# Attention with its heads alternated, blocks of the first token chunk between its pairs, and inputs in a ring of four

## The diff under test

- In `scores` and `back` the two heads alternate for each block. Their tails' scores share one bank, and the tail of the values is one matmul over both heads (`tail_probs`). The output has one bank instead of two, so `back(u)` waits for the copy of unit u-1.
- Tables `SLOT_A` and `SLOT_B` put 16 halves (gate and value of blocks 0 to 7 of chunk 0) into the iterations of units 4 to 15: one between `scores` and `states` of each, another behind `back` of units 5, 8, 11 and 14. Blocks 8 to 11 follow attention.
- Chunk 0 lies in batch 0, so its input is rounded straight from the attention output's bank: ACT writes `x_hi`, DVE `x_lo` (`first_x_rest`), and `back` of units 1 to 4 waits for that too. It is no longer loaded.
- `decay_k` and `decay_q` go from DVE to POOL. The weights' rounding goes from POOL to ACT (`weight_round`), by block, and the rests stay on POOL (`weight_rest`). All weight loads are issued by SP, between those of the units.
- Inputs use a ring of four places, loops are written out, the decay tables come in pieces by pair.
- The 8 DMAs that fill `rows` now read a DRAM table (`pads`), start after the last sigmoid of chunk 0 instead of its second, and POOL waits for them ahead of the first scatter.
- At the end POOL reads the count ahead of the last indirect DMA, and SP waits for that DMA instead of POOL.

```diff
+        qk_in = [r.place(f"qk_in{i}", [P, 2, S]) for i, r in enumerate((a, a, a, spare))]
...
+        RING = [0, 1, 2, 3] * 3 + [0, 1, 2, 0]
...
+        FIRST_HALF, EARLY = 4, 8
+        halves = [(g, f) for f in range(EARLY) for g in ("gate", "val")]
+        SLOT_A, SLOT_B = {}, {}
+        for u in range(FIRST_HALF, UNITS):
+            SLOT_A[u] = halves.pop(0)
+            if u in (5, 8, 11, 14):
+                SLOT_B[u] = halves.pop(0)
...
+            def load_unit(u):
+                b, hp, r = u // NP_, u % NP_, RING[u]
+                if TURN[u]:
+                    last = max(x for x in range(u) if RING[x] == r)
+                    sp.wait_ge(attn_ready, last + 1)
...
+            load_unit(0)
             sp.dma_start(k_decay_sb[:, :], k_decay).then_inc(const_in["k_decay"], 16)
...
+            load_decay(0)
+            sp.dma_start(tail_decay_sb[:, :, :], tail_decay).then_inc(const_in["tail_decay"], 16)
             sp.dma_start(cst[:, :], consts[:, 0:C_IOTA]).then_inc(const_in["cst"], 16)
...
+            load_unit(1)
+            load_decay(1)
+            load_unit(2)
+            load_decay(2)
+            load_weight(0, 0)
+            load_unit(3)
...
+            for u in range(10, 15):
+                load_unit(u)
+            load_weight(3, 0)
+            load_weight(3, 1)
+            load_unit(15)
...
+            def scores(u):
+                pe.wait_ge(qk_dma[RING[u]], 32 * TURN[u] + 32)
+                if u:
+                    pe.wait_ge(probs_ready, u)
+                for c in range(NBLK + 1):
+                    for h in range(2):
+                        mm = score(u, h, c)
+                mm.then_inc(score_ready, 1)
...
+            def back(u):
...
+                pe.wait_ge(probs_ready, u + 1)
+                if u:
+                    pe.wait_ge(attn_copied, u)
+                    pe.wait_ge(x0_lo_ready, min(u, NP_))
+                for c in range(NBLK):
+                    t = slice(P * c, P * c + P)
+                    for h in range(2):
+                        rows_ = slice(DH * h, DH * h + DH)
+                        pe.matmul(ATTN[rows_, t], kv_in[r][:, NBLK + c, rows_], probs[i][h][:, t],
                                   start=(c == 0), stop=False, skip_group_check=True)
...
+            for u in range(UNITS):
+                if u + 1 < UNITS:
+                    scores(u + 1)
+                half_of_first(SLOT_A.get(u))
+                if u + 1 < UNITS:
+                    states(u + 1)
+                back(u)
+                half_of_first(SLOT_B.get(u))
+            for f in range(EARLY, FB):
+                first_gate(f)
+                first_val(f)
...
+                if b == 0:
+                    act.copy(x_hi[:, hp, :], bank[1][:, 0:CH])
+                act.copy(xo[i][:, at:NBLK * P], bank[1][:, at:NBLK * P])
+                act.copy(xo[i][:, NBLK * P:S], bank[3][:, 0:TAIL]).then_inc(attn_copied, 1)
...
+            def first_x_rest(hp):
+                dve.wait_ge(attn_copied, hp + 1)
+                tt(x_lo[:, hp, :], bank[1][:, 0:CH], x_hi[:, hp, :].bitcast(F32), ALU.subtract).then_inc(x0_lo_ready, 1)
...
+            REST_AFTER = {4: (0,), 5: (1,), 6: (2,), 7: (3,), 8: (4,), 9: (5,), 10: (6,), 11: (7,), 12: (8,), 15: (9,)}
+            decay_k(0)
+            decay_q(0)
+            for u in range(1, UNITS):
+                decay_k(u)
+                decay_q(u)
+                for f in REST_AFTER.get(u, ()):
+                    weight_rest(f)
...
+            pool.wait_ge(sig_ready, FB)
             for e in range(E):
                 pool.dma_start(rows[e * REGION:e * REGION + FULL, :].rearrange("(n p) c -> p n c", p=P),
-                               yt[:, 2, :].rearrange("p (a c) -> p a c", a=1).to_broadcast([P, TE, ROW])
+                               pads.rearrange("p (a c) -> p a c", a=1).to_broadcast([P, TE, ROW])
                                ).then_inc(prefilled[e], 16)
...
+                if n == TILES - 1:
+                    n_over = over_count(pool)
                 pool.wait_ge(yc_copied, n + 1)
...
+                if n < TILES - 1:
+                    pool.wait_ge(added, 16 * n + 16)
+                    pool.sem_inc(rows_added, 1)
```

More of the change, by code:

```diff
@@ L64, in constants @@
     k_decay = gamma[None] ** (P - np.arange(P))[:, None]
+    tail_decay = decay[0:TAIL, :, 0:TAIL].reshape(TAIL, NP_, 2, TAIL).transpose(2, 0, 1, 3).reshape(P, NP_, TAIL)
     c = np.zeros((P, C_ALL))
@@ L321, in program @@
         UNITS = B * NP_
-        FILLS = 1 + NP_ + 4
-        AHEAD, DMA_AHEAD = 2, 16
+        RING = [0, 1, 2, 3] * 3 + [0, 1, 2, 0]
+        TURN = [RING[:u].count(RING[u]) for u in range(UNITS)]
+        FIRST_HALF, EARLY = 4, 8
[5 more added lines that the diff above has]
+                SLOT_B[u] = halves.pop(0)
+        assert not halves
         block = ctx.enter_context(nc.Block())
@@ L369, in _ @@
             sp.dma_start(noise_sb[:, :, :], noise).then_inc(small_in[2], 16)
-            with sp.Fori(0, B - 2) as b:
-                for hp in range(NP_):
-                    next_unit(b, hp)
+            load_unit(8)
+            load_weight(2, 0)
+            load_unit(9)
+            load_weight(2, 1)
+            for u in range(10, 15):
[3 more added lines that the diff above has]
+            load_unit(15)
             def load_x(c):
@@ L544, in _ @@
-            pe.wait_ge(fill_set, FILLS)
-            front(0, 0, first=True)
-            with pe.Fori(0, B - 1) as b:
-                for hp in range(NP_):
-                    front(b + (hp + 1) // NP_, (hp + 1) % NP_)
-                    back(b, hp)
+                for c in range(1, NBLK + 1):
+                    t = slice(P * c, min(P * c + P, S))
+                    o = ATTN[:, t] if c < NBLK else ATTN_TAIL[:, 0:TAIL]
+                    mm = pe.matmul(o, state[i][:, c - 1, :], qd[i][:, P * c - P:min(P * c, S - P)],
+                                   start=False, stop=True, skip_group_check=True)
@@ L612, in mlp @@
-                if first:
-                    pe.wait_ge(attn_copied, AHEAD + UNITS)
-                    pe.wait_ge(wo_lo_ready, 4)
+                    pe.wait_ge(sig_ready, FB * prev + FB + f - 1)
+                    gate(f)
+                    pe.wait_ge(h_ready, FB * prev + FB + f - 1)
+                    val(f)
+                    if f == 0:
+                        turn_y(prev, 2)
+                    if f == 1:
+                        logits(prev, 2)
+                    if f == 6:
+                        positions(prev)
@@ L615, in mlp, with output @@
+                output(c, turn_first)
+            def output(c, turn_first=False, first=False):
                 for j in range(TJ):
@@ L619, in mlp @@
                     for f in range(FB):
+                        if first and j == 0 and f % 3 == 0:
+                            pe.wait_ge(wo_lo_ready, f // 3 + 1)
                         if j == 0:
@@ L633, in mlp @@
                     mm.then_inc(y_ready, 1)
-            for hp in range(NP_):
-                if hp + 1 < NP_:
-                    front(B - 1, hp + 1)
-                else:
-                    pe.wait_ge(x_lo_ready, 1)
-                    pe.wait_ge(weight_step, 4)
-                    pe.wait_ge(probs_ready, 2 * UNITS - 1)
-                    gate(0, 0)
-                back(B - 1, hp)
+            scores(0)
+            pe.wait_ge(fill_set, 1)
+            states(0)
+            for u in range(UNITS):
[9 more added lines that the diff above has]
+                first_val(f)
             pe.wait_ge(small_in[0], 16)
@@ L647, in _ @@
             pe.wait_ge(const_in["cst"], 16)
-            mlp(0, None)
+            output(0, first=True)
             with pe.Fori(0, NCH - 2) as c:
@@ L804, in y_copy @@
             def y_copy(c, j):
-                if j == 2 and isinstance(c, int) and c == 0:
-                    for e in range(E):
-                        act.wait_ge(prefilled[e], 16)
                 for k in (2 * j, 2 * j + 1):
@@ L999, in decay_scores @@
-            def decay_scores(b, hp, first=False):
-                i, u = hp % 2, NP_ * b + hp
-                const_here(first, "decay")
+            def decay_scores(u):
+                i, hp = u % 2, u % NP_
+                if u == 0:
+                    dve.wait_ge(const_in["tail_decay"], 16)
+                if u < NP_:
+                    dve.wait_ge(decay_in[hp], 16)
+                dve.wait_ge(score_ready, u + 1)
+                if u >= 2:
+                    dve.wait_ge(attn_ready, u - 1)
@@ L1193, in _ @@
             dve.wait_ge(small_in[2], 16)
-            mlp(0, None)
+            for f in range(EARLY, FB):
+                first_product(f)
+                if f == EARLY + 1:
+                    wo_rest(0)
+                if f == EARLY + 2:
+                    wo_rest(1)
+                    wo_rest(2)
+            wo_rest(3)
+            h_rest(0, FB - 1)
+            x_rest(1)
             with dve.Fori(0, NCH - 2) as c:
```

486 lines of the change are left out of this document (228 added, 258 removed).

## The program it belongs to

```
def _attn_ref(q, k, v):                      # (4, 8, 576, 64) each
    scores = scale * np.matmul(q, k.transpose(0, 1, 3, 2))
    gamma = 1.0 - 2.0 ** (-5.0 - np.arange(H, dtype=np.float32))
    Dmat = np.where(rel >= 0, gamma[:, None, None] ** rel[None, :, :], 0.0)
    return np.matmul(scores * Dmat[None, :, :, :], v)

def _moe_ref(x, w_gate, w_val, w_out):       # x: 2304 x 512, hidden 1536
    gate = 1.0 / (1.0 + np.exp(-(x @ w_gate)))
    return gate * (x @ w_val) @ w_out
...
    # _moe2_ref: a router picks 2 of 8 experts for each token
    for e in range(E):
        for k in range(2):
            h = np.maximum(x[mask] @ w1[e], 0.0)
            out[mask] += top2_w[mask, k, None] * (h @ w2[e])
```

## Baseline

| | |
|---|---|
| median of 3 runs | 1066.78 us (1066.11 to 1066.83) |
| profiled execution: its own time | 1067.01 us |
| its span, first to last instruction | 1065.2 us |
| TensorE clock, mean granted share | 0.995 |
| PE busy | 1041.7 us |
| DVE, ACT, POOL busy | 390.7, 326.6, 160.1 us |
| DMA | 120.89 MB |

### One profiled run, no edit

The page is one execution under the profiler, slowest core; times in us unless marked ns, Lnnn a source line. Parts: engine busy times, 40 slices in busy tenths (PEclk is TensorE's granted clock), DMA queues, the critical chain, the costliest instruction groups (busy, mean ns, idle before and its releaser), DMA issues.

```text
span 1065.2 us, 15860 instructions
## 1 busy us (share of the span) xinstructions
PE 1041.7 (98%) x6300; PEld 963.0 (90%) x6300; DVE 390.7 (37%) x981; ACT 326.6 (31%) x547; POOL 160.1 (15%) x118
## 2 busy tenths in 40 slices
PE   7999999999999999999999999999999999999994
PEld 7999998998998998998998889899898989898983
DVE  5898331231230330330333536435252434343310
ACT  0111331421421421521423433434242424333320
POOL 1332720020020020020020311110202010111111
PEclk9999999999999999999999999999999999999997
DMA  9896696010010010020026237272716254442412
GB/s 301 277 306 212 224 367 224 1 60 30 0 60 29 0 64 25 0 76 13 1 93 235 91 60 218 72 225 61 222 25 179 70 149 109 132 127 40 109 16 35
DMA packets 53605, 120.89 MB, mean 113 GB/s; under 512 B 6128, under 2 KB 10480, under 8 KB 53552
## 3 DMA queue, kind: packets, MB, share of 16 engines
q1 hardware_dynamic: 37152, 73.59, 20.8%
q0 software_dynamic: 14096, 41.84, 15.1%
q10 hardware_dynamic: 2304, 4.72, 1.1%
HBM read 77.76 MB, written 42.38 MB: 113 GB/s over the span
## 4 chain that ended last, share of the span: by engine, by line
PE 94%; DMA 3%; DVE 1%; issue 1%; ACT 0%; SPq 0%; POOL 0%; DVEq 0%; POOLq 0%; ACTq 0%
PE bank L476 27%; PE bank L478 27%; PE bank L477 27%; PE bank L496 3%; PE bank L525 2%; PE bank L663 2%; PE bank L567 1%; PE bank L538 1%; DMA result<-y_out,idx 1%; PE bank L509 1%; DMA w_raw<-w 1%; PE bank L498 1%; PE bank L559 1%; DMA xT_scratch<-xo 1%; DMA k_in<-kT 1%
## 5 line engine op out<-in xcount | busy, mean ns | idle before, releaser
L971 DVE TENSOR_TENSOR h_raw<-bank,sig 128x384 f32<-128x384 f32 x72 | 40.1, 558 | 254.5 <-PE bank L478 254.5
L1401 POOL DMA_INDIRECT result<-y_out,idx x40 | 62.2, 1555 | 386.3 <-ACT y_out L900 279.7
L476 PE MATMUL bank<-x_hi,wg_hi 128*128 128x384 f32 x288 | 97.6, 339 | 0.0
L476 PE MATMUL bank<-x_hi,wv_hi 128*128 128x384 f32 x288 | 96.4, 335 | 1.0 <-DVE h_raw L971 1.0
L1386 POOL DMA_INDIRECT rows_scratch<-yt,slot_i x36 | 38.6, 1071 | 390.1 <-DVE slot_i L1126 380.9
L478 PE MATMUL bank<-x_hi,wg_lo 128*128 128x384 f32 x288 | 96.3, 335 | 0.0
L477 PE MATMUL bank<-x_lo,wg_hi 128*128 128x384 f32 x288 | 96.3, 334 | 0.0
L478 PE MATMUL bank<-x_hi,wv_lo 128*128 128x384 f32 x288 | 96.3, 334 | 0.0
L477 PE MATMUL bank<-x_lo,wv_hi 128*128 128x384 f32 x288 | 96.2, 334 | 0.0
L476 PE MATMUL bank<-wo_hi,h_hi 128*128 128x512 f32 x216 | 86.7, 401 | 0.0
L836 ACT ACTIVATE sig<-bank 128x384 f32<-128x384 f32 x72 | 35.4, 492 | 165.5 <-PE bank L478 165.5
(11 more groups left out here) (167 smaller groups left out, 2150.3 us busy)
## 6 DMA issues: line engine op xcount, KB each, us to landing
w_in<-w SPq DMA_DIRECT2D x16, 1024.0 KB, 6.2
w_raw<-w SPq DMA_DIRECT2D x32, 512.0 KB, 7.8
rows_scratch<-yt POOLq DMA_DIRECT2D x8, 1290.0 KB, 16.8
row_in<-rows_scratch SPq DMA_DIRECT2D x40, 258.0 KB, 2.8
result<-zeros POOLq DMA_DIRECT2D x1, 4864.0 KB, 42.0
q_in<-qT SPq DMA_DIRECT2D x16, 288.0 KB, 3.4
k_in<-kT SPq DMA_DIRECT2D x16, 288.0 KB, 4.2
xT_scratch<-xo ACTq DMA_DIRECT2D x16, 288.0 KB, 5.2
```

What stands on the lines that cost most here:

```text
L476: pe.matmul(o, a_hi, b_hi, start=first, stop=False)
L971: return dve.tensor_tensor(o, a, b, op)
L1401: pool.indirect_dma_start(out, bass.IndirectOffsetOnAxis(ap=idx[:, n:n + 1], axis=0), y_out[n % 3][:, :], None, compute_op=ALU.add,).then_ ...
```

## Expected

PE, busy 98%, was taken to bound the kernel. From 1067.0 us, 28.3 (attention and chunk 0) and 0.5 (the end) left 1038.2, or 1038.0 against the median of 1066.78; range 1026 to 1054, the forecast case's own 1030 to 1046.

## On the chip

The kernel now needs 2.8% less time.

The changed kernel takes 1037.57 us (median of 4 runs, 1037.08 to 1038.39) against 1066.8 us: a ratio of 0.972, 95% interval 0.9704 to 0.9735, 29.2 us faster. The forecast was 1038.0.

What follows compares the result with a forecast made beforehand.

Steps and rivals of the forecast that it cites:

- Bound: Whole kernel: PE, busy 98% of the span, bounds it, so PE's work and the gaps in it count.
- Heads that alternate: Attention units: alternating heads cut scores 2.68 to 1.34 us, values with tail 1.79 to 1.14, a unit 6.03 to 4.04.
- the open point: Scores of two heads on different array rows: no row showed such pairs; 1.34 us taken, bounds 2.68 and 1.0.
- Seams: Halves put between scores and states in 12 iterations, and alternating tails: 0.10 us a seam, 2 us in all, bounds 1 and 5.
- Start: Units 0 to 3: unit 0 ends near 19.7 us, then 4.4 a unit, so iteration u=4 begins at 32.9.
- DVE, POOL, ACT: Work beside PE per iteration in units 4 to 15: DVE some 4 us, POOL 4.5 (bounds 2.6 and 7.2), ACT 3.0.
- Moved DMAs: Fills of `rows`, started near chunk 0's first output matmul: cost nothing, and gain nothing, as they were hidden before.
- Output of chunk 0: First output matmul of chunk 0 starts at 131.5 us instead of 159.80, 28.3 us earlier.
- The end: After the last scatter: count read ahead of it and branch saved, -0.5 us, bounds +1 and -3.

Runs made afterwards that it cites:

- e8_halves_behind_back: The changed kernel with every half of chunk 0 behind the product with the states (`back`) instead of between scores and states: 1036.55 us.

## Looking back

### Why the prediction was right, and where two errors cancelled

- **Bound.** Right: PE was the bound, and what left it is what was gained. Giving scores, values and the end back one at a time costs 16.7 + 6.9 + 4.1 = 27.7 of the 29.2 us. These prices are no parts of a sum: taking the halves out from between the pairs costs 12.3 more, and the alternation alone gave 8.4, since each needs the cover of the other.
- **Heads that alternate.** 1.35 us for the scores (1.34 said), 0.52 for the states (0.52), 0.97 + 0.28 = 1.25 for values and tail (1.14 said). The step that took the values down by half was too large: they fell by a third. It had priced a matmul that does not alternate by the product with the states, 130 ns a record, but that one uses the whole array. The values took 1.46 us for 16 records head after head, 91 ns, and 61 ns alternating, which is the rate of the states (33 ns for half the columns). The product with the states was 0.98 (1.04). A unit is 4.10 us instead of 4.04. That two heads on different *rows* overlap was the open point, and no row of before had it.
- **Seams.** Mis-sized: 2 us, from 0.10 for each of 12 places and some for the tails. A half between scores and states took 2.31 us, 0.23 more than its 2.08 (57.74 to 58.02 and 59.78 to 60.05 are each 0.10 above the 0.17 between others). A half behind `back` took 50.00 - 46.87 less the 0.98 of the product, 2.15, so 0.07 more. That makes 12 x 0.23 + 4 x 0.07 = 3.0 us, and iterations of 6.4 and 8.56 instead of 6.1 and 8.2. With the unit's 0.06 in each of twelve units, these are the 1.7 us by which units 4 to 15 were forecast too short. The Trainium skill (TensorEngine Tiling (Array Packing), Key Properties) says that a change of the tiling mode drains the engine. The trace agrees in direction: a half between scores and states adds one such change, a half behind the product with the states, whose matmuls are 128 x 128 too, adds none, and it is 0.16 us cheaper. The price of a change can't be read from one distance of starts, though: at 47.73 to 48.00, where the mode stays, it is 0.27 as well, with a product that is 0.12 shorter.
- **Start.** Iteration u=4 began at 34.75, not 32.9. Unit 0 ended at 18.73, a microsecond earlier than forecast. Then units 3 and 4 had 3.4 us of waits for DMA: PE's own, and POOL's for `vn`, which PE shows as "issue". The forecast had called it close, but took the bandwidth of a later stretch, 340 GB/s, for a start in which the engines moved 296. The run with tables on ACT's queue shows why: with 19 issues fewer on SP the same window had 350 GB/s, so the issues were the limit and not the bytes.
- **DVE, POOL, ACT.** POOL: keys 1.10 us in the mean (1.15 said), queries 1.00 + 0.32, two rests 2.57, in all 5.0 us instead of 4.5: within an iteration of 6.4. The run without blocks shows how near it is. DVE had room, even with the decays: their 1.27 in the mean was for the most part a price of POOL's long subtractions, 0.68 without them.
- **Moved DMAs.** Cost nothing, as said. Each fill took 25.5 us to landing instead of 16.8, but the load of chunk 1 made PE wait for nothing, and the first scatter, at 200.29, comes when the engines have been nearly idle since 190 (a share of 0.05).
- **Output of chunk 0:** 135.05 instead of 131.5, so 24.75 us won instead of 28.3.
- **The end.** The term that failed. It was priced as a read moved ahead, 0.5 us, with -3 as its bound; it gave 4.1. The read is worth 0.4 by the medians and nothing by the traces. The other 3.7 came when SP took the last wait in POOL's place, and POOL's branch was no longer behind it: of the wait the prediction had nothing, and the branch it named without a price. The rows had held the amount: from one scatter's start to the next POOL needs 1.55 + 4.23 = 5.8 us, DMA and wait included, but from the last one's start to the end of the span it was 12.5. I had not asked what the other 6.7 were.

So 3.5 us too much in attention and 3.6 too little at the end made a forecast that is off by 0.4. The account of attention is confirmed, the closeness of the sum is luck.

What stays open is the cause of these 3.4 to 3.7 us. The end as a whole is shown in both kernels (4.1 and 4.6 us), its split in the changed one only. Whether it is POOL's wait itself or the branch behind it would show in a kernel in which POOL waits for the last scatter and takes no branch after it.

### What to carry to other kernels

Two matmul streams that use different halves of the array, by rows or by columns, should alternate instruction by instruction; but take the gain only where the other engines keep up, since the alternation alone gave 8 of 29 us here. Read idle time by what stands behind the named releaser: "issue" on PE was a POOL instruction that waited for a DMA. Do not take a decay's price from a mean that holds instructions another engine had held up: the short ones, 0.68 us, were the work. Try the last wait of a kernel on SP, with nothing left behind it on POOL, and the first loads on two queues: these two edits, of a few lines each, gave some 3.5 and 2.8 us.

### What the runs showed of the hardware that was not expected

- Waits of 2.25 and 2.57 us of PE in the midst of attention were each followed by the lower level of the granted clock (windows of 0.50 and 0.53), for three to six microseconds. So was a pair of waits in `e8_halves_behind_back`, 1.68 and 1.16 us with one unit's scores between them (0.50 from 26 to 28 us). The waits of 0.5 to 1.1 us in the changed kernel were not: its clock from 20 to 40 us was 1.00.
- At the start matmuls take about twice their later time while the profile's granted clock reads 1.00: scores at 12.20 in the changed kernel took 2.52 us, later 1.35.
- A decay of queries on DVE (128x384 and 128x64) took 5.43 us for the two beside POOL's cast and subtraction, and 0.69 when POOL was idle.
- From the last indirect DMA's start to the end of the span: 8.1 to 8.3 us where SP waits for it, 11.5 to 12.5 where POOL does, with its branch behind the wait.
- Fills of `rows` from DRAM took 25.5 us to landing, from SBUF 16.8, at the same bytes. They ran beside other transfers in both kernels, so the source alone is not shown to be the cause.
- Values head after head (64 columns of the array in use, 128 streamed) gain a third from alternation, scores (64 rows in use) gain half.
